# Own name tiles for the last three slots of an expert layer's scatter

## The edit

Three more `sid` tiles are made, and the steps of slots 22, 23 and 24 copy their names into these, each into its own. The wait for the scatter of slot t - 2 moves, in these three steps, from ahead of the copy to ahead of the write of `y`, which an empty slot doesn't have. The loops over the slots before them are as they were. At the end GpSimd still waits for all scatters to land.

```diff
-        sid = [sb(f"sid{u}", [P, 2], F32) for u in range(2)]
+        LAST_SLOTS = 3
+        sid = [sb(f"sid{u}", [P, 2], F32) for u in range(2 + LAST_SLOTS)]
...
-            def scatter(t, u):
-
+            def scatter(t, u, names=None):
+
+                names = u if names is None else names
                 pool.wait_ge(y_out, FROM + t + 1)
                 stand_alone(pool)
                 nc.gpsimd.indirect_dma_start(
-                    out=out_rows, out_offset=bass.IndirectOffsetOnAxis(ap=sid[u][:, 0:1].bitcast(I32), axis=0),
+                    out=out_rows, out_offset=bass.IndirectOffsetOnAxis(ap=sid[names][:, 0:1].bitcast(I32), axis=0),
                     in_=y[u][:, :], in_offset=None, bounds_check=TOK - 1, oob_is_err=False).then_inc(scattered[u], 16)
...
-            scatter(NSLOT - 3, 0)
-            scatter(NSLOT - 2, 1)
-            scatter(NSLOT - 1, 0)
+            scatter(NSLOT - 3, 0, 2)
+            scatter(NSLOT - 2, 1, 3)
+            scatter(NSLOT - 1, 0, 4)
...
-            def step(t, u, one, two, uses, sure):
-                def name_slots():
-
+            def step(t, u, one, two, uses, sure, names=None):
+                own = names is not None
+                names = names if own else u
+
+                def wait_scattered():
                     if not isinstance(uses, int) or uses:
                         dve.wait_ge(scattered[u], 16 * uses)
+
+                def name_slots():
+
+                    if not own:
+                        wait_scattered()
                     src = slots[:, bass.ds(t, 1), :].rearrange("p a b -> p (a b)")
-                    nc.vector.tensor_copy(sid[u][:, :].bitcast(I32), src.bitcast(I32)).then_inc(sid_done, 1)
+                    nc.vector.tensor_copy(sid[names][:, :].bitcast(I32), src.bitcast(I32)).then_inc(sid_done, 1)
                     dve.wait_ge(sid_done, t + 1)
...
                     low_parts(dve, target, "w2")
                     name_slots()
+                    if own:
+                        wait_scattered()
                     dve.wait_ge(mm2_done, FROM + t + 1)
-                    nc.vector.tensor_scalar(y[u][:, :], sbank[:, 2, :], sid[u][:, 1:2], None, ALU.mult).then_inc(y_out, 1)
+                    nc.vector.tensor_scalar(y[u][:, :], sbank[:, 2, :], sid[names][:, 1:2], None,
+                                            ALU.mult).then_inc(y_out, 1)
...
-            step(NSLOT - 3, 0, True, True, (NSLOT - 3) // 2, False)
-            step(NSLOT - 2, 1, True, False, (NSLOT - 3) // 2, False)
-            step(NSLOT - 1, 0, False, False, (NSLOT - 1) // 2, False)
+            step(NSLOT - 3, 0, True, True, (NSLOT - 3) // 2, False, 2)
+            step(NSLOT - 2, 1, True, False, (NSLOT - 3) // 2, False, 3)
+            step(NSLOT - 1, 0, False, False, (NSLOT - 1) // 2, False, 4)
```

## The program it belongs to

```python
def _moe2_ref(x, w_gate, w_local, w1, w2):
    logits = np.einsum('bsd,de->bse', x, w_gate)
    local_gate = 1.0 / (1.0 + np.exp(-np.einsum('bsd,de->bse', x, w_local).squeeze(-1)))
    for b in range(B):
        prev_e = -1
        for s in range(S):
            fresh_e = int(np.argmax(logits[b, s]))
            e = fresh_e if (s == 0 or local_gate[b, s] < 0.5 or prev_e < 0) else prev_e
            prev_e = e
            p = softmax(logits[b, s])
            out[b, s] = p[e] * (np.maximum(x[b, s] @ w1[e], 0.0) @ w2[e])
```

## Where the time went without the edit

| | before |
|---|---|
| time, median of 3 | 816.16 us (813.64 to 816.41) |
| profiled execution | 817.29 us, span 815.6 us |
| PE busy | 746.7 us (92%) |
| DVE busy | 460.1 us (56%) |
| POOL busy | 198.6 us (24%) |
| L1532 POOL DMA_INDIRECT out_dram<-y,sid | x25, 1010 ns each |
| L1697 DVE y<-sbank,sid | x22, 750 ns each |
| last matmul starts | 800.38 us |

### One profiled run, no edit

How to read it: one execution, slowest core, us unless ns; L and a number is a source line. 1 busy time by engine, 2 the same in 40 slices (tenths; PEclk the granted TensorE clock), 3 DMA queues, 4 the chain that set the end, 5 groups by cost and what they waited for, 6 DMA issues and landing times.

```text
span 815.6 us, 15406 instructions
## 1 busy us (share of the span) xinstructions
PE 746.7 (92%) x4901; PEld 641.7 (79%) x4902; DVE 460.1 (56%) x1021; ACT 346.1 (42%) x750; POOL 198.6 (24%) x374
## 2 busy tenths in 40 slices
PE   4799999999799999999999955799999999999892
PEld 2688888988688998997988935588888888887772
DVE  7689888998526334435424548457364574554221
ACT  2478777777533044044134123335334434351110
POOL 4268888655400000000000001112212212112121
PEclk9999999999999999999999975799999999999997
DMA  6724333431000001001001048716244454301010
GB/s 159 234 59 90 80 68 85 92 85 40 17 0 1 2 1 58 0 0 58 0 0 58 2 148 323 256 30 252 93 187 162 166 200 157 128 28 53 18 51 12
DMA packets 80925, 70.44 MB, mean 86 GB/s; under 512 B 61352, under 2 KB 61352, under 8 KB 80842
## 3 DMA queue, kind: packets, MB, share of 16 engines
q1 hardware_dynamic: 76874, 58.52, 22.9%
q0 software_dynamic: 4000, 11.28, 4.2%
HBM read 59.72 MB, written 11.90 MB: 88 GB/s over the span
## 4 chain that ended last, share of the span: by engine, by line
PE 86%; DVE 4%; SPq 4%; issue 2%; DMA 2%; ACT 1%; POOL 0%; POOLq 0%; ACTq 0%; DVEq 0%
PE sbank L1143 27%; PE sbank L1736 10%; PE sbank L1738 10%; PE sbank L1737 10%; PE tbank L780 4%; PE sbank L809 3%; PE obank L853 3%; PE sbank L810 3%; PE obank L780 3%; PE obank L1191 2%; PE obank L859 2%; SPq L407 1%; PE tbank L1721 1%; PE tbank L1761 1%; PE obank L1761 1%
## 5 line engine op out<-in xcount | busy, mean ns | idle before, releaser
L1532 POOL DMA_INDIRECT out_dram<-y,sid x25 | 25.3, 1010 | 217.7 <-DVE y L1697 214.3
L1521 POOL COPY gid<-slots 128x1 int32 (+1 forms) x25 | 6.4, 255 | 291.3 <-DVE slots L1421 282.9
L1736 PE MATMUL sbank<-w_high,xsT_h 128*128 x184 | 75.0, 408 | 2.0 <-DVE xsT_l L1661 1.8
L1245 DVE TENSOR_TENSOR w_low<-w_low,w_high (+1 forms) x64 | 74.0, 1218 | 0.7 <-ACT w_high L1601 0.3
L1738 PE MATMUL sbank<-w_low,xsT_h 128*128 x184 | 72.7, 395 | 0.0
L1737 PE MATMUL sbank<-w_high,xsT_l 128*128 x184 | 72.3, 393 | 0.0
L584 ACT ACTIVATE probs<-sbank,nmax 128x128 f32<-128x128 f32 (+3 forms) x128 | 67.5, 535 | 10.5 <-DVE nmax L687 10.1
L1736 PE MATMUL sbank<-w_high,hidT_h 128*128 x176 | 71.0, 404 | 0.1
L809 PE MATMUL sbank<-k,q 128*128 128x256 f32 (+1 forms) x192 | 69.5, 373 | 0.8 <-ACT probs L584 0.8
L1601 ACT CAST w_high<-w_low (+1 forms) x64 | 62.3, 1052 | 16.5 <-SPq L1490 16.5
L1738 PE MATMUL sbank<-w_low,hidT_h 128*128 x176 | 68.9, 391 | 0.0
(11 more groups left out here) (249 smaller groups left out, 1925.8 us busy)
## 6 DMA issues: line engine op xcount, KB each, us to landing
w_low<-in_moe_w_dram SPq DMA_DIRECT2D x16, 2048.0 KB, 13.7
k_raw<-in_k_dram SPq DMA_DIRECT2D x32, 128.0 KB, 2.5
q_raw<-in_q_dram SPq DMA_DIRECT2D x32, 128.0 KB, 2.6
v_raw<-in_v_dram SPq DMA_DIRECT2D x32, 128.0 KB, 2.3
x_dram<-x SPq DMA_DIRECT2D x4, 1024.0 KB, 4.4
win_raw<-in_moe_w_in_dram SPq DMA_DIRECT2D x1, 2048.0 KB, 8.6
wsg_raw<-in_moe_w_sg_dram SPq DMA_DIRECT2D x1, 1152.0 KB, 6.2
wout_raw<-in_moe_w_out_dram SPq DMA_DIRECT2D x1, 1024.0 KB, 10.8
```

The lines of the kernel that those rows point to most:

```text
L1245: nc.vector.tensor_sub(w, w.bitcast(F32), piece(w_high, high_place, i).bitcast(F32)).then_inc(wlow_done, 1)
L1736: nc.tensor.matmul(dst, xh, wh, start=first, stop=False)
```

## Measured

Change in run time: -0.21%.

| | before | after |
|---|---|---|
| time, median | 815.0 us (812.84 to 818.0, 20 runs) | 813.39 us (811.6 to 816.13, 20 runs) |
| ratio to before, 95% interval | | 0.9979 (0.9969 to 0.9989) |
| profiled execution | 817.29 us, span 815.6 us | 814.73 us, span 813.0 us |
| PE busy | 746.7 us | 746.1 us |
| start of scatter 21 | 802.47 us | 802.16 us |

The change makes the kernel 0.2% faster: 0.0021 x 815 = 1.7 us, with the interval 0.9 to 2.5 us. The kernel before has by now 20 runs, and their median is 815.0 us.

The account below looks back on a forecast made before the run. After the last product, a relay of VectorE copies, GpSimd scatters and landings was taken as the bound. Removing two landings gains 2.45 us, less 2 x 0.17 for the relay's pace: about 2.1 us, so 814.1 us, range 811.8 to 816.3.

Parts of the forecast that it names:

- The 814.1 us: Whole kernel: predicted time with the change, range 811.8 to 816.3 us; within 0.5% of before given chance 0.89.
- The gain of 2.1 us: Empty slots at the end: 2.45 us less 2 x 0.17 us if the relay sets the pace, or 0.26%.
- the last three slots are empty: End of the kernel: 22 slots hold data, so the change acts only after the last real product.
- The pace of 1.33 us: Scatters 21 to 24: GpSimd starts one every 1.33 us when nothing holds it.
- a relay of empty steps: Empty steps: signals between VectorE, TensorE and ScalarE may set the pace at about 1.5 us, leaving 2.1 us gain.
- the 2.45 us: Last scatter: starts 2.45 us earlier, 806.46 instead of 808.91, if all four scatters keep GpSimd's pace of 1.33 us.
- The 1.22 to 1.26 us from a copy to its scatter: Last slots: time read from the rows between a name copy's start and its scatter, 1.22 to 1.26 us.
- the landing of scatter 22 took 3.86 us: Before the change: slot 24's copy waited for scatter 22, 3.86 us to land; the change removes this wait.
- The fear that scatters close behind each other would slow the last landing: Last landing: may slow from 2.1 us towards 3.86 us, leaving a gain under 1 us.
- Longer matmuls from shifted addresses: Matmuls, 746.7 us busy: 0.6% longer from shifted addresses, ending about 820.5 us; slower by over 0.5% given 0.04.

Follow-up runs that it names:

- the repeat of the kernel before: The unchanged kernel before, run once more as if it were a new kernel, against itself: 815.0 us, ratio 0.9996 (0.9985 to 1.0008).

## Looking back

### Why the prediction was right

The tokens of this run fill 22 of the 25 slots, which are counted from 0, so scatter 21 is the last one with data, and scatters 22, 23 and 24 belong to empty slots. The main cause of the outcome: with the change the empty steps of slots 23 and 24 no longer wait until two earlier scatters have landed, and the last scatter starts 4.19 us behind the last one with data instead of 6.44 us. That is 2.25 us of a span of 815.6 us, and in the profile the kernel ends that much sooner behind its last product, because nothing else decides the end there: the stretch behind the last scatter was 6.69 us before and 6.65 us after. The timed gain was 1.7 us (0.9 to 2.5 us). With the same tiles but the waits kept, the last scatter started 6.37 us behind, and no time was gained (ratio 1.0018 and 1.001 in two sets).

The predicted time and the predicted gain are to be judged apart. The 814.1 us were 816.16 - 2.1, from a median of three executions; twenty gave 815.0 us for the kernel before. From there the same 2.1 us would have given 812.9 us, and 813.39 us were measured. So the time missed by 0.7 us because the start was 1.2 us too high and the gain 0.4 us too large, and the two partly cancelled, which is luck. The gain of 2.1 us is the part that was worked out, and it is the part that held.

Point by point:

- That the last three slots are empty, so that the change acts only behind the last product, held: GpSimd's wait for the 22 products stayed at 214.3 and 214.4 us.
- The pace of 1.33 us for scatters that nothing holds held for two of the three gaps (1.33 and 1.31 us). The third was 1.55 us. The prediction had allowed for a relay of empty steps, signals handed from engine to engine, that keeps a pace of about 1.5 us in both later gaps, which gave 2.1 us. It had no row for that 1.5 us. The relay showed in one gap only, so the chain gained 2.25 us, between the 2.1 and the 2.45 us worked out. With no copies and no waits on landings in the empty steps the last gap was still 1.49 us, so it is the relay's; in the run without empty scatters the chain of waits leads that relay back to TensorE's sequencer.
- The 1.22 to 1.26 us from a copy to its scatter were read rightly; the 1.26 us are those of slot 22, whose copy started at 802.54 us, a row that the earlier trace rows leaves out.
- That the landing of scatter 22 took 3.86 us, and not the 2.1 us of the quickest landings, was read right and mattered. With only slot 23 freed of its wait, its scatter started earlier, but VectorE then waited 3.51 us for scatter 22, and the last scatter started 6.32 us behind scatter 21: nothing gained. With only slot 24 freed it started 5.23 us behind. Of 2.25 us, the second wait is worth 1.2 us by itself, and the first is worth its 1.0 us only once the second is gone, since the two lie one behind the other on VectorE. These are numbers of the profile; in the timed executions the 1.2 us did not show (ratio 1.0003, 0.999 to 1.0016).
- The fear that scatters close behind each other would slow the last landing, and give back over 1 us, did not come true: 6.65 us from the last scatter's start to the end, against 6.69 us. In every run with an empty last scatter this was 6.64 to 6.71 us.
- Longer matmuls from shifted addresses, the way in which the time could have ended on the other side, did not show in its size of 0.6% (about 4.5 us): TensorE was busy 746.1 us after and 746.7 us before. A smaller cost of this kind isn't excluded.

The timed gain is 1.7 us (0.9 to 2.5 us), and 2.0 us in a second set, where the profile says 2.3 us by the tail, the time from the start of scatter 21 to the end of the span. All kernels that were tried with own tiles in use lie 0.3 to 1.6 us above what their tails say; those that take the names straight from the table, without own tiles, do not (2.4 us gained by time, 2.3 us by the tail). Three unused tiles alone gave a ratio of 1.0003. What this offset is was not settled; the estimate of 2.1 us lies inside both intervals.

The larger part of the cost was not touched by the change: the empty slots' scatters themselves. When GpSimd issues none for an empty slot, the span ends 7.4 us behind the last scatter with data instead of 10.8 us (ratio to the kernel before 0.9948 and 0.9938 in two sets, against 0.9979 and 0.9975 with the change), and with the names taken from the table as well the kernel took 808.89 us, ratio 0.9928 (0.9908 to 0.9949). That skips nothing the output needs, since an empty slot's names are all out of bounds.

### What to carry to other kernels

At the end of this kernel two waits for stores to land stood on the path, and the store behind the dearer one (3.86 us) wrote nothing. So look at the end of a kernel for buffers that are shared by steps with no work in them. Where waits lie one behind the other on one engine, take them out from the last backwards or all together: here the first alone was worth nothing, the second alone 1.2 us, both 2.25 us of the profile. And before making such a wait cheaper, ask if the operation that it guards is needed: leaving out three empty scatters gained more (3.4 us of tail) than not waiting for two landings (2.25 us).

### What the hardware showed that was not expected

An empty scatter, all of whose rows are out of bounds, still sends 80 packets, as the one with data does, and lands 2.10 us after it starts at the least. The Trainium skill, in "DMA: Bandwidth & Descriptors", section "Anatomy of one DMA — SWDGE (gpsimd) path", gives about 2.0 us as the fixed part of a DMA issued by GpSimd, whatever its size. The 2.10 us here agree.

Scatter 22, empty as well, took longer in every run that shows its landing: 3.86 us in the kernel before and 3.91 us in its repeat, 3.79, 3.74 and 3.66 us in three others. In two more the copy that waited for it started 3.70 and 3.50 us behind it. The empty scatter 23 took 2.10 us. The packets of the kernel before between 805.4 and 806.3 us, and between 806.3 and 806.8 us:

```profile
q0 software_dynamic: 71, 0.00, 3.9%
```

```profile
q14 instruction: 1, 0.01, 4.0%
q0 software_dynamic: 5, 0.00, 1.5%
```

Four of the 80 had come before 805.4 us; 71 follow at once, and the last 5 come apart from them, at about 806.5 us, 1.2 us ahead of the copy that waited for this scatter. Five of 80 are a sixteenth. The Trainium skill, "DMA: Bandwidth & Descriptors", section "Why a DMA increments its semaphore by 16 and not by 1", says that for a DMA issued by GpSimd each of 16 engines adds its own one when its part is done and that only the full 16 means landed. By that, one late sixteenth is enough to hold the waiting engine, and the trace is in line with it.

A packet of instructions of 0.02 MB (queue q8) was fetched at 805.2 us, 1.3 us ahead of the late five. In the traces of eleven kernels and repeats (all but those without empty scatters) a late group of scatter 22 goes with an instruction packet. In seven, the kernel before among them, only q8 came ahead of the late packets, and one group of five was late, 2.3 to 2.75 us behind the scatter's start where the other 75 came at 1.55 to 1.8 us. In four (the kernel with the change, twice, own tile for slot 23 alone, and names from the table) a second instruction packet (q14) came at 1.55 to 1.7 us as well, and a second group of five was late. Scatter 23, with no instruction packet less than 1 us ahead of its packets, had no late group in any of the five runs counted (2.10 us to land in the one whose landing is shown). In the repeat of the kernel before, q8 came at 1.85 us, behind the first 75 and still ahead of the late five (2.7 us). That a fetch delays one sixteenth is thus likely, but argued and not shown: these edits moved q14 only along with other things. The landing comes 1.15 us behind the last packet of scatter 22 and 0.35 us behind that of scatter 23; why is open too.
